# When ScalarE and VectorE split the next expert's weights: beside or behind the slot's own copies

## The diff under test

In a slot with split steps, ScalarE now does the first relu and the first high part of the hidden rows before step 0, and steps 1 to 7 after all of its copies. VectorE does step 0 after the first remainder, steps 1 to 3 after its copies, and steps 4 to 7 after the scaled result. TensorE no longer loads `spar` from the table but takes the lowest bit of `order`.

```diff
             def act_slot(s, order=None, into=None):
 
+                relu(s, 0)
+                ht_hi_out(s, 0)
                 if order is not None:
                     act.wait_ge(slot_done, s + 1)
                     split_hi(order, into, (0,))
-                relu(s, 0)
-                if order is not None:
-                    split_hi(order, into, (1,))
-                ht_hi_out(s, 0)
-                if order is not None:
-                    split_hi(order, into, (2,))
                 relu(s, 1)
                 xt_hi_out(s + 1)
                 ht_hi_out(s, 1)
                 if order is not None:
-                    split_hi(order, into, range(3, SPLITS))
+                    split_hi(order, into, range(1, SPLITS))
@@
             def dve_slot(s, order=None, into=None, near=False):
-                if order is not None:
-                    split_lo(order, into, (0, 1))
                 ht_lo_out(s, 0)
                 if order is not None:
-                    split_lo(order, into, (2,))
+                    split_lo(order, into, (0,))
                 index(s + 2, near)
                 xt_lo_out(s + 1)
                 ht_lo_out(s, 1)
                 dve.wait_ge(y_free, s + 1)
                 nc.vector.tensor_copy(idx[:, 1:2], perm[:, bass.ds(s, 1), 0].bitcast(I32))
                 if order is not None:
-                    split_lo(order, into, (3, 4, 5))
+                    split_lo(order, into, (1, 2, 3))
                 y_out(s)
                 if order is not None:
-                    split_lo(order, into, range(6, SPLITS))
+                    split_lo(order, into, range(4, SPLITS))
@@
             def one_slot(s):
                 order = entry(pe, "order", s, 1, E)
-                par = entry(pe, "spar", s, 0, 1)
+                par = order & 1
```

## What the kernel has to compute

```python
expert_idx = np.argmax(logits, axis=1)
gate_w = probs[np.arange(N), expert_idx]
for e in range(E):                       # E = 8, N = 2304, D = 512, F = 1024
    mask = expert_idx == e
    if not mask.any():
        continue
    h = np.maximum(x[mask] @ w1[e], 0.0)
    out[mask] = gate_w[mask, None] * (h @ w2[e])
```

## Baseline

| what | before |
|---|---|
| time of the profiled execution, its span | 683.08 us, 681.4 us |
| busy share of TensorE, VectorE, ScalarE, GpSimd | 96%, 66%, 48%, 32% |
| one high part of a split step (ScalarE, L718), x40 | 1054 ns |
| one remainder of a split step (VectorE, L1238), x40 | 1221 ns |
| one raw load of a step (512 KB), x40, issue to landing | 4.4 us, median |
| undisturbed slots on TensorE: 477.93 to 490.52, 490.52 to 503.15 | 12.6 us each |

### Profiler output for the unedited kernel

One profiled execution on the slowest core, in us unless ns is written; L12 is line 12 of the kernel. 1 busy time (PEld: TensorE's weight loads), 2 busy tenths in 40 slices (PEclk: granted clock), 3 DMA queues, 4 the chain that ended last, 5 costly groups with the idle time before them and its releaser, 6 DMA issues.

```text
span 681.4 us, 14848 instructions
## 1 busy us (share of the span) xinstructions
PE 652.6 (96%) x4265; PEld 531.5 (78%) x4266; DVE 449.3 (66%) x1057; ACT 325.9 (48%) x700; POOL 218.8 (32%) x305
## 2 busy tenths in 40 slices
PE   6999999999899999999999988899999989999995
PEld 5888888888688888887888776678788868878874
DVE  6899899888348989889999867372222267262221
ACT  4777777777244445444454553262121365262211
POOL 4666666665011222212144263111111111111111
PEclk9999999999999999999999989999999998999998
DMA  6233443431300110101004051543311177241101
GB/s 198 78 119 96 125 119 93 125 102 44 126 31 32 43 50 31 62 31 58 37 32 171 31 140 33 186 156 92 111 44 46 46 260 244 89 154 31 46 33 39
DMA packets 33576, 61.02 MB, mean 90 GB/s; under 512 B 9713, under 2 KB 10865, under 8 KB 33410
## 3 DMA queue, kind: packets, MB, share of 16 engines
q1 hardware_dynamic: 29458, 49.77, 22.7%
q0 software_dynamic: 3936, 10.51, 4.8%
q10 hardware_dynamic: 144, 0.29, 0.1%
HBM read 47.24 MB, written 13.84 MB: 90 GB/s over the span
## 4 chain that ended last, share of the span: by engine, by line
PE 85%; DVE 5%; issue 3%; ACT 3%; DMA 2%; SPq 0%; ACTq 0%; DVEq 0%; POOL 0%; POOLq 0%
PE H L1479 14%; PE OE L1593 14%; PE HE L1593 14%; PE OUT L1489 12%; PE ring L1391 8%; PE O L1406 7%; PE S L1380 6%; PE HTP L1587 2%; PE TR L1509 2%; PE S L1373 2%; DMA raw<-in_w 1%; PE XTP L1571 1%; ACT wx L718 1%; DVE wx L1238 1%; DMA scr<-x_rows,idx 1%
## 5 line engine op out<-in xcount | busy, mean ns | idle before, releaser
L1593 PE MATMUL OE<-wx,t_hi 128*128 (+1 forms) x320 | 103.9, 406 | 2.6 <-DVE t_lo L1259 1.6
L1593 PE MATMUL HE<-wx,x_hi 128*128 (+1 forms) x320 | 104.3, 407 | 1.3 <-DVE x_lo L1254 0.9
L516 POOL TENSOR_SCALAR prob<-prob,rinv 128x512 f32<-128x512 f32 (+2 forms) x144 | 84.6, 608 | 55.9 <-DVE rinv L867 55.9
L1489 PE MATMUL OUT<-wx,t_hi 128*128 128x512 f32 x288 | 90.9, 397 | 1.0 <-DVE t_lo L985 1.0
L995 DVE SCALAR_TENSOR_TENSOR dot<-x,emb_b 128x512 bf16<-128x512 f32 x120 | 90.7, 790 | 0.0
L631 ACT ACTIVATE prob<-S,nmax 128x512 f32<-128x512 f32 (+2 forms) x144 | 77.8, 561 | 25.6 <-DVE nmax L859 25.6
L1479 PE MATMUL H<-wx,x_hi 128*128 128x512 f32 x288 | 81.2, 404 | 2.2 <-DVE x_lo L955 1.9
L770 ACT ACTIVATE scr<-HE 128x512 f32<-128x512 f32 x40 | 23.9, 597 | 102.9 <-PE HE L1593 102.4
L1593 PEld LDWEIGHTS HE<-wx,x_hi 128*128 128x128 f32 x320 | 58.0, 190 | 18.5 <-issue 7.7
L859 DVE TENSOR_REDUCE nmax<-S 128x1 f32<-128x512 f32 (+2 forms) x144 | 65.6, 509 | 9.8 <-PE S L1383 9.3
L1259 DVE TENSOR_TENSOR t_lo<-HTP,t_hi 128x512 fp32r<-128x512 f32 x40 | 27.6, 690 | 65.0 <-ACT t_hi L775 64.9
(11 more groups left out here) (204 smaller groups left out, 1189.0 us busy)
## 6 DMA issues: line engine op xcount, KB each, us to landing
raw<-in_w SPq DMA_DIRECT2D x40, 512.0 KB, 4.4
x_rows<-x SPq DMA_DIRECT2D x18, 256.0 KB, 2.3
k_raw<-in_kT SPq DMA_DIRECT2D x15, 288.0 KB, 3.0
vm<-in_v_main SPq DMA_DIRECT2D x16, 256.0 KB, 2.5
wraw<-in_w_moe SPq DMA_DIRECT2D x16, 256.0 KB, 3.3
x_rows_ahead<-x SPq DMA_DIRECT2D x14, 256.0 KB, 2.1
q_raw<-in_qT SPq DMA_DIRECT2D x16, 144.0 KB, 3.0
q_raw<-in_qT SPq DMA_DIRECT2D x16, 128.0 KB, 2.7
```

Of the source, the lines that this page charges most:

```text
L516: nc.gpsimd.tensor_scalar(p, p, rinv[:, r:r + 1], 1.0, ALU.mult, ALU.mult).then_inc(norm_done, 1)
L1489: last = T.matmul(OUT[:], x[:, k, :], w[:, 2 * KD + k, :], start=(k == 0 and n == 0), stop=(k == KF - 1 and n == 2))
L1593: mm = T.matmul(to, x[:, k, :], wx[:, bass.ds(par, 1), part, chunk, :].rearrange("p o n -> p (o n)"), start=(first and n == 0), stop=(last ...
```

## Expected

TensorE was taken to bound the slots at 12.6 us each. New waits of about 10 us plus lowered clock made 13 to 16 us of loss, against some 8.5 now: 689 us, range 680 to 698.

## Timing with the edit

The edit cost 2.1% of the run time.

The changed kernel takes 697.07 us (median of four runs, 696.47 to 697.45). The kernel before, now with a fourth run, has a median of 682.49 us (680.44 to 686.06). The ratio is 1.0207, with a 95% interval of 1.017 to 1.0244: the changed kernel is slower by about 14.6 us.

A forecast was written before the change was run, and what follows sets the result against it.

The forecast's parts named there:

- the relief: In the four blocks of split steps beside slots, moving the copies ahead of the steps frees about 7.5 us in all.
- the path of the loss and its first number: Step 7's load starts when remainder 3 ends, about 10.4 us after the slot's relu; next relu stands behind step 7.
- the landing of the last load: At each block's end, step 7's load lands about 4 us after VectorE has finished step 3.
- TensorE's waits: Behind each of the four blocks TensorE idles 2 to 2.9 us for the next relu, about 10 us in all.
- The lowered clock: Behind one or two of TensorE's four waits its granted clock falls, costing about 3 us for each such wait.
- the next relu, taken as 0.5 us behind step 7: At each block's end, step 7 ends near 15.5 us and the next slot's relu starts near 16, where 12.6 is due.
- the table load that TensorE saves: On TensorE in the slots, the load of `spar` that is no longer made was hidden nearly everywhere.

## Review

### Why the prediction had the cause and the direction right, and the size wrong

**The main cause.** The change is slower because VectorE makes the remainders of split steps 1 to 3 only after the slot's copies. These remainders free the raw buffers, so the second four loads of each expert's weights start late and close together; step 7 waits for the last of them, ScalarE goes through its work in order, and the next slot's relu, for which TensorE waits, stands behind step 7. In four slots TensorE waited 4.04, 5.92, 4.12 and 4.95 us for that relu. With those four loads left out and every split step kept (those halves of the weights then stay uncomputed), the waits were gone and the kernel took 673.05 us (the kernel before beside it: 684.7), where the changed one takes 697.07. With ScalarE's old order put back and VectorE's new one kept, it took 697.14 us, with waits of 2.85 to 5.90 us.

**Right in kind: the relief.** The prediction said that moving the copies ahead frees about 7.5 us of waits inside the blocks. Three of the four slots that carry a block show it in the changed kernel itself: they take 12.40 to 12.51 us, before 13.11 to 13.23. With the second four loads left out, what remains over undisturbed slots in and behind the blocks is about 3 us, of 8.1 us in the kernel before: some 5 us of relief, which the late loads buried.

**Right: the path of the loss and its first number.** The prediction let step 7's load start when remainder 3 ends, put that end at 10.4 us after the slot's first relu, and let the next relu stand behind step 7. Remainder 3 ended 10.15 us after the relu in the first block, and 10.1 to 10.9 in the others.

**Wrong: the landing of the last load.** This is the step that failed. From the end of remainder 3 to the start of step 7 the prediction took 4 us, as read in the kernel before, although it moved remainders 1 to 3, and with them the loads, together. It took 5.4, 6.3, 5.5 and 6.4 us in the four blocks. In the first, the last three loads are asked for within 2.64 us, where before the last two alone took 3.90, and the DMA engines were busy 94% of the time until step 7, before 51%. With loads of half the size it took 3.2 to 3.4 us. So the next relu came 17.1, 19.0, 18.0 and 18.05 us after the one before it, where the prediction reckoned 16: 8.2 us more in all, of which the landing is 7.6. What follows from it came out longer in turn:

- *TensorE's waits, put at 2 to 2.9 us, about 10 us in all.* They were 4.0 to 5.9 us, 19.0 in all.
- *The lowered clock, put behind one or two of the four waits.* It was lowered behind all four: granted 0.54 to 0.71 in the 5 to 6 us that follow, and 1.00 after that. What the slots lost beyond the waits is 8.4 us (27.4 - 19.0), 1.5 to 2.7 us each, not the 3 us that were read from the one case before. The two levels are 1.2 and 2.4 GHz; a mean such as 0.71 is a stretch that holds both. The Trainium skill lists the same two states (TensorE: Matmul & The Clock Gate, Part 1, the table of the two states).

A smaller miss stands beside it: *the next relu, taken as 0.5 us behind step 7.* That holds where the next slot has no split steps. In the second block it has, and there ScalarE reads three entries of the table ahead of the relu instead of one: step 7 ends at 562.99 us, the relu begins at 564.50. The chain of work shows the three reads starting at 562.58, 563.27 and 563.88 us, 0.6 to 0.7 us apart with the register operations behind each; the read's own record is 0.27 us long. The Trainium skill gives such a load a floor of about 600 ns (DMA: Bandwidth & Descriptors, section "Latency and other measured facts"); the distance from read to read in this trace agrees.

**Wrong, in the other direction: the table load that TensorE saves.** The prediction took it as hidden nearly everywhere. No idle time of TensorE is put down to it in the trace, but undisturbed slots went from 12.58 to 12.38 us. The lowest bit alone, put into the kernel before, gave a ratio of 0.9959 (0.9938 to 0.998). The sign was in the profile before: the first 18 products of an undisturbed slot took 4.33 us in the chain of work, while 18 products inside a slot run at 0.23 us each, 4.1 us.

Summed: 19.4 us more in the four blocks and the slots behind them, 3.6 us less because an undisturbed slot is 0.2 us shorter, and 1.55 us less in a wait for gathered rows that varies from run to run, give the 14 us between the two profiled spans. The predicted 689 us had 13 to 16 us of loss against some 8.5 before; the blocks lost 27.5 against 8.1. That 697.07 us still lies inside the stated range of 680 to 698 owes something to luck: the gain of some 3 us from the table load, which the prediction left out, hid part of the larger loss.

### What to carry to other kernels

A step that frees a buffer is also the start of the next load into it. Before moving such a step behind something urgent, follow the chain buffer free, load issued, load landed, consumer, and see what stands behind the consumer on its engine; moving the copies ahead of the weights saved a copy's wait and made the next slot's copy pay it back with interest. Read a load's landing time from loads that are in flight together as closely as the changed order will put them. And where an engine seems busy throughout, compare the length of the same group at the edge of a loop body and inside it: a register load can cost time that no idle column shows.

### What the runs showed of the hardware

Whether TensorE's clock fell behind a wait did not go by the wait's length alone. Behind a wait of 1.93 us, with the second four loads of each expert halved, the stretch from 623 to 628 us was granted 0.66; behind 2.85 us, with ScalarE's old order put back, the stretch from 585.4 to 589 us was granted 1.00. The matmuls show it too: the four transposes behind the wait take 0.66 us at full clock, and 1.11 or 1.12 us where it has fallen before they restart. Stretches of the run with the loads halved, behind waits of 2.24 and 1.93 us (busy us per engine, TensorE's granted clock, DMA share, GB/s):

```profile
583.50:587.50 4.00, 3.81 (x23) 3.28 (x24) 1.66 (x4) 1.93 (x5) 0.08 (x1) 1.00 1.01 410
623.00:628.00 5.00, 4.98 (x22) 4.12 (x22) 1.50 (x4) 1.74 (x3) 0.00 (x0) 0.66 0.00 0
```

Of the twelve waits of 1.9 to 5.9 us behind blocks in the three kernels with late loads (the changed one, ScalarE's old order put back, the loads halved), the clock stayed up behind three, of 2.00, 2.24 and 2.85 us. So the price of one short wait can't be forecast to better than some 2 us here.

Waits ahead of the blocks moved the time as well: the wait for the gathered rows of the first slot in the loop was between 0.93 and 3.34 us in the six profiles, which is why the cause was read from the slots and not from single times.
